# Attention on one core: value products and transposes issued in turn in two slots of each pair

**Trace summary.** The page is one execution under the profiler, slowest core; times in us unless marked ns, Lnnn a source line. Parts: engine busy times, 40 slices in busy tenths (PEclk is TensorE's granted clock), DMA queues, the critical chain, the costliest instruction groups (busy, mean ns, idle before and its releaser), DMA issues.

```text
span 957.7 us, 17388 instructions
## 1 busy us (share of the span) xinstructions
PE 942.3 (98%) x6382; PEld 859.4 (90%) x6382; DVE 658.7 (69%) x998; ACT 535.5 (56%) x979; POOL 285.5 (30%) x280
## 2 busy tenths in 40 slices
PE   8999999999999999999999999999999999999997
PEld 5766667689999999999999999998899998999986
DVE  4888888876647465574857648877779868676543
ACT  4555555456644576445866457556567555665433
POOL 0133314726500156001550015650045620255100
PEclk9999999999999999999999999999999999999999
DMA  6464645426311452214422143331153221423022
GB/s 124 109 167 113 164 120 133 123 80 189 99 56 56 137 171 68 66 44 172 136 68 66 46 170 107 89 99 55 54 190 100 88 66 45 132 85 95 20 67 66
DMA packets 157889, 96.62 MB, mean 101 GB/s; under 512 B 65264, under 2 KB 141168, under 8 KB 157808
## 3 DMA queue, kind: packets, MB, share of 16 engines
q1 hardware_dynamic: 156464, 94.96, 34.2%
q10 hardware_dynamic: 1344, 0.56, 0.3%
HBM read 81.27 MB, written 14.22 MB: 100 GB/s over the span
## 4 chain that ended last, share of the span: by engine, by line
PE 82%; DVE 6%; ACT 4%; issue 3%; DMA 3%; POOL 1%; SPq 0%; ACTq 0%; DVEq 0%
PE ps L1193 32%; PE ps L1305 18%; PE ps L1317 12%; PE ps L1169 4%; PE ps L1176 4%; PE ps L1163 4%; PE ps L1151 2%; PE ps L1183 1%; DVE wHL L922 1%; ACT wHL L614 1%; DMA wop<-in_moe_w_in 1%; PE ps L1366 1%; DVE wHL L927 1%; PE ps L1136 1%; DMA wop<-in_moe_w_gate 1%
## 5 line engine op out<-in xcount | busy, mean ns | idle before, releaser
L1193 PE MATMUL ps<-xt,wHL 128*128 128x384 f32 x1440 | 255.1, 326 | 0.7 <-ACT u L664 0.7
L1193 PEld LDWEIGHTS ps<-xt,wHL 128*128 128x128 f32 x1440 | 237.0, 189 | 1.4 <-ACT u L664 1.3
L1193 PE MATMUL ps<-xb,wHL 128*128 128x384 f32 x1080 | 198.8, 327 | 2.0 <-DVE col L994 1.6
L475 POOL TENSOR_TENSOR wop<-wop 128x256 f32<-128x256 f32 x60 | 56.4, 939 | 462.1 <-DMA wop<-in_moe_w_val 219.8
L1305 PE MATMUL ps<-uHL,wo 128*128 128x384 f32 x1152 | 189.2, 326 | 0.3 <-DVE uHL L1028 0.2
L1305 PEld LDWEIGHTS ps<-uHL,wo 128*128 128x128 f32 x1152 | 187.2, 189 | 1.4 <-issue 0.9
L1193 PEld LDWEIGHTS ps<-xb,wHL 128*128 128x128 f32 x1080 | 178.7, 189 | 5.3 <-DVE col L994 4.9
L1028 DVE TENSOR_TENSOR uHL<-u,uHL 128x768 fp32r<-128x768 f32 x84 | 80.5, 958 | 100.9 <-ACT uHL L712 100.9
L712 ACT ACTIVATE uHL<-u 128x768 fp32r<-128x768 f32 x84 | 70.6, 840 | 136.9 <-PE ps L1305 75.0
L1317 PE MATMUL ps<-wo,uHL 128*128 128x512 f32 x648 | 141.5, 379 | 0.3 <-DVE uHL L1028 0.3
L1317 PEld LDWEIGHTS ps<-wo,uHL 128*128 128x128 f32 x648 | 122.0, 189 | 18.4 <-DVE uHL L1028 1.5
(11 more groups left out here) (118 smaller groups left out, 1158.7 us busy)
## 6 DMA issues: line engine op xcount, KB each, us to landing
wo_raw<-in_moe_w_out SPq DMA_DIRECT2D x84, 256.0 KB, 2.7
wop<-in_moe_w_in SPq DMA_DIRECT2D x48, 256.0 KB, 3.3
wop<-in_moe_w_gate SPq DMA_DIRECT2D x36, 256.0 KB, 3.4
wop<-in_moe_w_val SPq DMA_DIRECT2D x36, 256.0 KB, 3.2
xr<-x_scratch SPq DMA_DIRECT2D x12, 384.0 KB, 5.1
x_scratch<-x2sb SPq DMA_DIRECT2D x6, 768.0 KB, 3.3
xr<-x_scratch SPq DMA_DIRECT2D x6, 768.0 KB, 8.1
out_x<-osb SPq DMA_DIRECT2D x17, 256.0 KB, 3.0
```

Source lines behind the costliest of these rows:

```text
L1193: mm = pe.matmul(ps[:, bank, 0:N], wHL[n % 2][:, k, b, i * P:(i + 1) * P], alternate(x[:, a, i]), start=start and i == 0 and m == 0, stop= ...
```

**Old kernel.**

| | before |
|---|---|
| median of three runs | 960.26 us (958.89 to 964.57) |
| the profiled execution | 959.47 us, span 957.7 us |
| TensorE busy | 942.3 us (98%) |
| VectorE busy | 658.7 us (69%) |
| ScalarE busy | 535.5 us (56%) |
| GpSimd busy | 285.5 us (30%) |
| granted TensorE clock | 0.999 over the span |

**Computes.**

```python
def _attn_ref(q, k, v):                     # (4, 8, 576, 64) float32: 32 heads
    scores = scale * np.matmul(q, k.transpose(0, 1, 3, 2))
    scores = np.where(block_i >= block_j, scores, -1e9)   # blocks of 64
    scores = scores - np.max(scores, axis=-1, keepdims=True)
    attn = np.exp(scores)
    attn = attn / (np.sum(attn, axis=-1, keepdims=True) + 1e-09)
    return np.matmul(attn, v)

def reference(**kwargs):
    attn_out = _attn_ref(q, k, v)
    x = attn_out.transpose(0, 2, 1, 3).reshape(2304, 512)
    x = _moe_ref(x, w_in, w_out)            # h = x @ w_in; (h * tanh(softplus(h))) @ w_out
    return _moe2_ref(x, w_gate, w_val, w_out2, rms_g)   # RMS norm, silu gate, w_out2
```

**Modification.** It acts in the first and the last of the four slots of an iteration. In the last slot the four steps of `pv(g, 3)` and the six transposes of tile 2 were issued one group behind the other; now two transposes follow each of the first three steps, one for each head, and the fourth step comes last. The two banks of transposes are now both signalled in the last turn. In the first slot the three steps of `pv(g - 1, 2)` are followed by two transposes each, first those of tile 1 and then those of tile 0. The numbers of matmuls and transposes, their shapes and their banks are the same.

```diff
+            def pv_step(g, t, j):
+                for p in range(2):
+                    rhs = pT0[:, p] if t == 0 else pT[t][:, p, j]
+                    mm = pe.matmul(ps[64 * p:64 * p + 64, PVB, P * t:P * t + P], raw_v[g % 2][:, j, p, :], rhs,
+                                   start=j == 0, stop=j == t, skip_group_check=True)
+                return mm
+
             def pv(g, t):
                 for j in range(t + 1):
-                    for p in range(2):
...
+                    mm = pv_step(g, t, j)
                 return mm
+
+            def transposed(t, p, j, bank, at):
+                return pe.transpose(ps[:, bank, at + P * j:at + P * j + P], prob[t][:, p, P * j:P * j + P], ident[:])
...
                     pe.wait_ge(pT_out, n + 4)
-                    pv(g - 1, 2).then_inc(pv_done, 1)
+                    pv_step(g - 1, 2, 0)
                     pe.wait_ge(exp_done, 4 * g - 1)
-                    probT(g - 1, 1, 0, ring(g, PT1), 0)
-                    probT(g - 1, 1, 1, ring(g, PT1), 256).then_inc(pT_ps, 1)
-                    probT(g - 1, 0, 0, ring(g, PT0), 0)
-                    probT(g - 1, 0, 1, ring(g, PT0), 128).then_inc(pT_ps, 1)
+                    transposed(1, 0, 0, ring(g, PT1), 0)
+                    transposed(1, 0, 1, ring(g, PT1), 0)
+                    pv_step(g - 1, 2, 1)
+                    transposed(1, 1, 0, ring(g, PT1), 256)
+                    transposed(1, 1, 1, ring(g, PT1), 256).then_inc(pT_ps, 1)
+                    pv_step(g - 1, 2, 2).then_inc(pv_done, 1)
+                    transposed(0, 0, 0, ring(g, PT0), 0)
+                    transposed(0, 1, 0, ring(g, PT0), 128).then_inc(pT_ps, 1)
...
                     pe.wait_ge(pT_out, n + 10)
-                    pv(g, 3).then_inc(pv_done, 1)
+                    pv_step(g, 3, 0)
                     need(pe, x_last, g)
                     pe.wait_ge(exp_done, 4 * g + 2)
-                    probT(g, 2, 0, ring(g, PT2A), 0).then_inc(pT_ps, 1)
-                    probT(g, 2, 1, ring(g, PT2B), 0).then_inc(pT_ps, 1)
+                    for j in range(3):
+                        first_head = transposed(2, 0, j, ring(g, PT2A), 0)
+                        second_head = transposed(2, 1, j, ring(g, PT2B), 0)
+                        if j == 2:
+                            first_head.then_inc(pT_ps, 1)
+                            second_head.then_inc(pT_ps, 1)
+                        mm = pv_step(g, 3, j + 1)
+                    mm.then_inc(pv_done, 1)
```

More of the change, by code:

```diff
@@ L1170, in probT @@
                 return tr
+            def pv_step(g, t, j):
[4 more added lines that the diff above has]
+                return mm
             def pv(g, t):
                 for j in range(t + 1):
-                    for p in range(2):
-                        rhs = pT0[:, p] if t == 0 else pT[t][:, p, j]
-                        mm = pe.matmul(ps[64 * p:64 * p + 64, PVB, P * t:P * t + P], raw_v[g % 2][:, j, p, :], rhs,
-                                       start=j == 0, stop=j == t, skip_group_check=True)
-                return mm
+                    mm = pv_step(g, t, j)
+                return mm
+            def transposed(t, p, j, bank, at):
+                return pe.transpose(ps[:, bank, at + P * j:at + P * j + P], prob[t][:, p, P * j:P * j + P], ident[:])
             def pv_last(g):
```

**After the run.** New time over old: 1.0181, so slower.

The changed kernel takes 977.87 us (median of four runs, 977.30 to 981.03), the kernel before beside it 961.88 us. The ratio is 1.0181, with a 95% interval of 1.0149 to 1.0212: slower by about 1.8%. The profiled execution took 977.49 us with a span of 975.7 us, against 957.7 us: 18.0 us more in the two profiled executions.

What follows compares the result with a forecast made beforehand. The prediction took TensorE, with no idle time in attention, as the bound. The base of 960.3 us plus 24.5 for shape changes less 1.6 for a hidden wait gave 983 us; it predicted 982 us, range 968 to 991.

Steps and rivals of the forecast that it cites:

- TensorE sets the pace of attention: Attention: TensorE is busy 11.97 us of a 12 us stretch, VectorE 10.00, ScalarE 6.27; an iteration takes 11.94 us.
- The cost of a change of tile shape: TensorE, first and last slots: the array drains wherever tile shape changes, about 0.17 us each, 9 more changes an iteration.
- the price of a change: TensorE's matmul groups: about 0.17 us no matmul pays for; 9 x 0.17 = 1.5 us an iteration, 24 us in all.
- the hidden wait: Value products waiting for VectorE's copies: later arrival hides perhaps 0.1 us an iteration, 1 to 2 us in all.
- the sum: Whole kernel: 960.3 + 24.5 - 1.6 = 983 us, from the base, the added shape changes and the hidden wait.
- a base taken too low: Whole kernel before the change: the time the forecast starts from, 960.3 us.
- VectorE's copies of tile 2: VectorE in attention: its copies still fit behind the scores, so they should add nothing.
- The way to the other side: TensorE's groups: 0.17 us is long-group start-up, weight loads hide, up to 0.3 us an iteration returns; about 955 us; no separate chance.

**Why the prediction was right, and where it was too high.**

**TensorE sets the pace of attention.** The prediction took this from 11.97 us busy in 12 us, and it held: what was added to TensorE's order came through to the end. An iteration grew from 11.94 to 13.19 us, the fifteen distances between the first and the last pair by 18.4 us together, and the two feed-forward layers behind did not change (753.0 us from the last transposes of attention to the end before, 753.5 after).

**The cost of a change of tile shape.** The main cause of the slowdown is a fixed gap on TensorE each time the next matmul uses another tile shape than the one in front, which the prediction read as a drain of the array: 128*64 for value products, 128*128 for transposes, 64*128 for masks and scores. Issuing products and transposes in turn makes nine more such changes in each of the 16 iterations, at 0.15 us each. Three measurements carry it. With only the last slot in turn, five more changes, an iteration without a disturbance (the shortest time that recurs; in longer ones VectorE was held up) grew by 0.76 us and the kernel took 973.25 us; with only the first, four more, it grew by 0.49 us (0.60 less 0.1 of a wait that is now hidden) and the kernel took 967.09 us; and 0.76 + 0.49 is the 1.25 us of both. With the products widened to the whole array, so that they have the transposes' shape, issuing them in turn cost nothing: 987.90 us in turn against 991.02 us grouped, and none of the 171 waits of 0.17 us that the changed kernel's trace has in front of its products and transposes. And with the transposes of tile 2 cut to the shape of the mask behind them, the gap between the two was gone. The Trainium skill, page "TensorEngine Tiling (Array Packing)", section "Key Properties", states that "Changing tiling mode (not just tile) drains the TensorE"; these runs agree, with 0.15 us for each change.

**The size.** The step that was too high is the price of a change. The prediction read 0.17 us from what two long groups took beyond their matmuls and multiplied by nine, 1.53 us an iteration or 24.5 us in all. Each added change lengthened the iteration by 0.15 us, 1.35 us an iteration or 21.6 us in all: 2.9 us too much. The weight loads do wait 0.17 us in front of a group; why the distances grow by less is not shown. Less the hidden wait of 0.1 us, sixteen iterations give 20.0 us, where the prediction had 22.9. The profiled executions differ by 18.0 us, mostly because tile 4's products of the first pair begin 0.9 us earlier in the changed kernel although nine added changes already lie in front of them; no run shows why. The medians differ by 16.0 us, on runs that spread by 4 to 6 us. So of the 6.9 us between the slowdown of the sum and the measured one 2.9 are that term, and the rest is the start of attention and the spread of the runs. That the forecast came within 4 us of the time (977.87 against 982) owes something to a base taken too low, 960.3 us where 961.9 was measured beside the changed kernel.

**The hidden wait.** The prediction let 0.1 us an iteration come back where products had waited for VectorE's copies. It came: from the start of the scores ahead of tile 1's products to those products it is now 0.82 us instead of 0.92. That VectorE's copies of tile 2, which start later now, would still fit behind the scores held too, since the four scores of 512 columns ahead of tile 2's products still take 112.39 - 111.35 = 1.04 us.

**The way to the other side.** The rival was that 0.17 us is the start of any long group, and that a transpose's weights load under the products next to it. That would have given about 955 us, and it fell: each small group pays 0.15 us of its own, nearly as much as a long one, unless its neighbours have the same shape.

**What to carry to other kernels.**

On an engine that is never idle, count the changes of tile shape in the order of the matmuls. Each costs a fixed time, 0.15 us here, so matmuls of one shape belong together, and interleaving across shapes has to win back more than that at every change. To read this from a profile, divide distances between starts by counts: busy shares hide such gaps, since the last matmul counts as busy until its modelled end. And before shortening the busiest engine, look at the next one in the chain: cutting six transposes into row halves took 0.39 us from their group, and the products behind then waited 0.22 us longer for VectorE's copies.

**What the runs showed of the hardware that was not expected.**

- Float32 transposes of 64 rows by 128 columns, whose two row halves go to two different PSUM banks, overlap: six blocks took 0.42 us as halves up to the mask behind them, where twelve halves one behind the other would take 0.64. As whole blocks they took 0.81 us, of which about 0.15 us is the gap to the mask. The Trainium skill, page "TensorEngine Tiling (Array Packing)", section "Restrictions and Gotchas", says that row tiles cannot access one PSUM bank at the same time; the halves here go to two banks, and no run shows what happens otherwise.
- A float32 product on 64 columns of the array costs about half of one on the whole array where, as here, the products of two heads use the two halves of the columns in turn: a step of four matmuls took 0.213 us against 0.45 us.
- A VectorE addition of 8 elements took 2.81 us, 0.16 elsewhere, while GpSimd ran an instruction of 3.44 us, and ended within 0.03 us of it. Ten more of such additions in three other profiles ended 0.02 or 0.03 us after a GpSimd instruction. The Trainium skill, page "SBUF — State Buffer", section "Who interferes with whom", says that a VectorE instruction in a mode that uses two ports contends with GpSimd, and that whichever is issued first holds the shared pair for the whole instruction. These rows fit that; the traces do not name the mode of the addition. Cutting some of GpSimd's instructions brought 1.8 and 2.9 us with overlapping intervals, so its worth in time stays open.
